# Routed mixture of experts behind clustered attention: last feed-forward step in halves, first expert item by high rows, logit sums a head earlier

**Profiler page.** One profiled execution on the slowest core, in us unless ns is written; L12 is line 12 of the kernel. 1 busy time (PEld: TensorE's weight loads), 2 busy tenths in 40 slices (PEclk: granted clock), 3 DMA queues, 4 the chain that ended last, 5 costly groups with the idle time before them and its releaser, 6 DMA issues.

```text
span 834.6 us, 13743 instructions
## 1 busy us (share of the span) xinstructions
PE 804.2 (96%) x4370; PEld 681.0 (82%) x4371; DVE 450.1 (54%) x795; ACT 383.4 (46%) x757; POOL 347.0 (42%) x343
## 2 busy tenths in 40 slices
PE   7999999999999948999999999999999999999995
PEld 4899999999999836888888888888888888888884
DVE  5688888888888875212212212335445444555452
ACT  3788888888888845222223223212223322332222
POOL 6436654354642118678857857766000100010001
PEclk9999999999999977999999999999999999999999
DMA  4344433324111147699859859665000100010001
GB/s 108 99 118 155 121 97 101 116 66 128 48 49 35 57 131 241 217 373 327 293 201 335 269 201 349 256 227 177 1 1 1 50 1 1 0 51 1 1 0 51
DMA packets 45428, 105.43 MB, mean 126 GB/s; under 512 B 5200, under 2 KB 12880, under 8 KB 44368
## 3 DMA queue, kind: packets, MB, share of 16 engines
q1 hardware_dynamic: 29584, 60.92, 22.1%
q0 software_dynamic: 15808, 44.04, 15.8%
HBM read 92.37 MB, written 6.29 MB: 118 GB/s over the span
## 4 chain that ended last, share of the span: by engine, by line
PE 93%; ACT 3%; DVE 2%; DMA 1%; issue 1%; POOL 0%; POOLq 0%; SPq 0%; DVEq 0%
PE ps L1468 16%; PE ps L1511 15%; PE ps L1435 13%; PE ps L1455 13%; PE ps L1256 7%; PE ps L1272 4%; PE ps L1242 4%; PE ps L1243 4%; PE ps L1270 4%; PE ps L1284 3%; PE ps L1196 2%; PE ps L1445 2%; PE ps L1216 2%; PE ps L1207 1%; PE ps L1177 1%; PE ps L1413 1%
## 5 line engine op out<-in xcount | busy, mean ns | idle before, releaser
L396 POOL TENSOR_TENSOR weights<-raw_w,weights 128x2048 fp32r<-128x2048 f32 x34 | 157.2, 4627 | 47.7 <-DMA weights<-in_moe_w 35.6
L1511 PE MATMUL ps<-weights,g_t 128*128 128x512 f32 x576 | 140.8, 394 | 0.8 <-DVE g_t L1122 0.8
L1468 PE MATMUL ps<-y_t,weights 128*128 128x512 f32 x576 | 139.6, 391 | 0.0
L1511 PEld LDWEIGHTS ps<-weights,g_t 128*128 128x128 f32 x576 | 107.3, 188 | 25.1 <-DVE g_t L1122 2.1
L1468 PEld LDWEIGHTS ps<-y_t,weights 128*128 128x128 f32 x576 | 108.1, 188 | 24.0 <-POOL weights L396 0.2
L1435 PE MATMUL ps<-weights,x_t 128*128 x456 | 112.2, 402 | 1.7 <-DVE x_t L1088 1.7
L927 DVE TENSOR_TENSOR p_t<-ps,p_t 128x384 fp32r<-128x384 f32 x192 | 98.9, 551 | 27.5 <-ACT p_t L629 27.1
L567 POOL DMA_INDIRECT out<-y_sb,order_u x12 | 11.8, 982 | 236.9 <-ACT y_sb L778 235.1
L1455 PE MATMUL ps<-weights,h_t 128*128 x456 | 109.4, 395 | 0.3 <-DVE h_t L1094 0.3
L1435 PEld LDWEIGHTS ps<-weights,x_t 128*128 128x128 f32 x456 | 85.9, 192 | 20.2 <-issue 2.3
L762 ACT ACTIVATE ps<-g_a,half 128x512 f32<-128x512 f32 x48 | 33.2, 692 | 145.9 <-DVE g_b L1117 145.9
(11 more groups left out here) (178 smaller groups left out, 1080.4 us busy)
## 6 DMA issues: line engine op xcount, KB each, us to landing
raw_w<-in_moe_w SPq DMA_DIRECT2D x32, 1024.0 KB, 6.4
weights<-in_moe_w POOLq DMA_DIRECT2D x28, 1024.0 KB, 9.2
qk_t<-qk_t SPq DMA_DIRECT2D x32, 192.0 KB, 2.6
raw_w<-in_moe_w_in SPq DMA_DIRECT2D x4, 1024.0 KB, 6.1
weights<-in_moe_w_in POOLq DMA_DIRECT2D x4, 1024.0 KB, 7.8
raw_w<-in_moe_w_out SPq DMA_DIRECT2D x4, 1024.0 KB, 7.4
weights<-in_moe_w_out POOLq DMA_DIRECT2D x4, 1024.0 KB, 11.7
raw<-in_q SPq DMA_DIRECT2D x16, 192.0 KB, 2.8
```

What stands on the lines that cost most here:

```text
L396: pool.tensor_tensor(weights[:, unit % 2, 1, c * CHUNK:(c + 1) * CHUNK], low_chunk(unit, c), high_chunk(unit, c).bitcast(F32), ALU.subtrac ...
L1468: last = mm(ps[:, UP_BANKS[n % 2], :], wi[:, a, k, f * P:(f + 1) * P], y_ts[g % 2][:, b, k, :], start=(k == 0 and j == 0), stop=(k == KC - ...
L1511: last = mm(ps[:, t, :], g_t[:, n % 2, a, t * P:(t + 1) * P], wo[:, b, f, :], start=(f == 0 and j == 0), stop=(f == FC2 - 1 and j == 2))
```

**Starting point.**

| what | value |
|---|---|
| time, median of 3 | 832.93 us (832.7 to 833.83) |
| the profiled execution's own time | 836.38 us |
| its span | 834.6 us |
| PE busy | 804.2 us, 96% |
| DVE busy | 450.1 us, 54% |
| ACT busy | 383.4 us, 46% |
| POOL busy | 347.0 us, 42% |
| mean granted clock of TensorE | 0.984 |

**Computes.**

```python
def _attn_ref(q, k, v, centroids):          # 2 batches, 8 heads, 768 rows, head size 64
    ...
    mask = q_assign[:, :, :, None] == k_assign[:, :, None, :]
    scores = np.where(mask, scale * np.matmul(q, k.transpose(0, 1, 3, 2)), -1000000000.0)
    ...
    return np.matmul(attn, v)

def _moe_ref(x, w_gate, w_output_gate, w1, w2):   # x 1536 x 512, 8 experts, F 1024
    e_idx = np.argmax(x @ w_gate, axis=1)
    ...
        h = np.maximum(x[mask] @ w1[e], 0.0)
        out[mask] = gate_w[mask, None] * eom[mask, e, None] * (h @ w2[e])

def _moe2_ref(x, w_in, w_out):              # hidden size 2048
    h = x @ w_in
    g = np.where(h >= 1, h, np.where(h <= -1, 0.0, (h + 1) ** 2 / 4))
    return g @ w_out
```

**Modification.** The last of the 48 steps of the final stage is made in two halves of 256 tokens, in banks 7 and 5, with semaphores of their own, and the down products of its last two steps are ordered by tile. The first half of the first item's hidden products begins when the high part of its rows is there, with the products that need the low part last. The six sums of the first batch's logits stand in the head before the last, three in each of two steps.

```diff
@@ -73,7 +73,9 @@
 ZEROS = NT // 2
 IDLE_BANK = 3
 WARM = (11, 11, 9)
-LAST_DOWNS = ((14, (0, 1, 2)), (15, (0,)), (14, (3,)), (15, (1, 2, 3)))
+LAST = GROUPS * 16 - 1
+HALF_BANKS = (7, 5)
+LAST_DOWNS = tuple((f, (t,)) for t in range(GROUP) for f in (14, 15))
 PIECES = 4
 PIECES_AT = (2, 4, 8, 10)
 CHUNK_AT = (3, 4, 7, 9)
@@ -255,6 +257,8 @@
         yt_done, yth_done, ytl_done = sem("yt_done"), sem("yth_done"), sem("ytl_done")
         f_done, over_done, sq_done, last_done = sem("f_done"), sem("over_done"), sem("sq_done"), sem("last_done")
         g_done, gh_done, gl_done = sem("g_done"), sem("gh_done"), sem("gl_done")
+        up_half, over_half, sq_half, g_half = sem("up_half"), sem("over_half"), sem("sq_half"), sem("g_half")
+        gh_half, gl_half = sem("gh_half"), sem("gl_half")
         f2_done, acc_done, o_done, stored = sem("f2_done"), sem("acc_done"), sem("o_done"), [sem(f"stored{u}") for u in range(2)]
 
         block = ctx.enter_context(nc.Block())
@@ -757,10 +761,12 @@
             for i in range(ITEMS - 3, ITEMS):
                 item(i, i % 2, i // 2, False, ITEMS - 1 - i)
 
-            def square_and_high(n):
+            def square(n):
                 act.wait_ge(over_done, 2 * (n + 1))
                 act.activation(ps[:, UP_BANKS[n % 2], :], g_a[:, n % 2, :], ACT.Square, bias=half[:], scale=0.5)\
                     .then_inc(sq_done, 1)
+
+            def high(n):
                 act.wait_ge(g_done, n + 1)
                 if n >= 2 and (n - 2) % FC2 == FC2 - 1:
                     act.wait_ge(acc_done, GROUP * (n // FC2))
@@ -768,6 +774,30 @@
                     act.wait_ge(f2_done, n - 1 - (n - 2) // FC2)
                 act.activation(g_t[:, n % 2, 0, :], ps[:, UP_BANKS[n % 2], :], ACT.Copy).then_inc(gh_done, 1)
 
+            def square_half(a):
+                c = slice(a * BANK // 2, (a + 1) * BANK // 2)
+                act.wait_ge(over_half, 2 * (a + 1))
+                act.activation(ps[:, HALF_BANKS[a], 0:BANK // 2], g_a[:, LAST % 2, c], ACT.Square, bias=half[:], scale=0.5)\
+                    .then_inc(sq_half, 1)
+
+            def high_half(a):
+                c = slice(a * BANK // 2, (a + 1) * BANK // 2)
+                act.wait_ge(g_half, a + 1)
+                act.wait_ge(f2_done, LAST - 1 - (LAST - 2) // FC2)
+                act.activation(g_t[:, LAST % 2, 0, c], ps[:, HALF_BANKS[a], 0:BANK // 2], ACT.Copy).then_inc(gh_half, 1)
+
+            def square_and_high(n):
+                square(n)
+                high(n)
+
+            def last_steps():
+                square(LAST - 1)
+                square_half(0)
+                high(LAST - 1)
+                high_half(0)
+                square_half(1)
+                high_half(1)
+
             def outputs(g):
 
                 for t in range(GROUP):
@@ -779,6 +809,9 @@
 
             for g in range(GROUPS):
                 for f in range(FC2):
+                    if g * FC2 + f == LAST - 1:
+                        last_steps()
+                        break
                     square_and_high(g * FC2 + f)
                     if g == 0 and f == 0:
                         act.wait_ge(y_added, ITEMS)
@@ -902,13 +935,14 @@
                                              rsum[:, 1, c].unsqueeze(2).broadcast_to([P, HALF, width]), ALU.mult)
                 last.then_inc(norm_done, 1)
 
-            def sum_logits(tiles, b, heads=H):
+            def sum_logits(tiles, b, heads=H, signal=True):
 
                 dve.wait_ge(spread_done, SPREAD if b else BH)
                 for c in tiles:
                     last = dve.tensor_reduce(glog[:, c, b], glog_h[:, c, b, 0:heads].rearrange("p h e -> p e h"),
                                              AX.X, ALU.add)
-                last.then_inc(glog_done, 1)
+                if signal:
+                    last.then_inc(glog_done, 1)
 
             def attend(h, u, first, ahead):
                 un = 1 - u
@@ -938,8 +972,8 @@
                     if s == 5 and ahead >= 2:
                         highest_label(h + 2)
                         one_hot(h + 2)
-                    if s == 2 and ahead == 0:
-                        sum_logits(range(QT), 0)
+                    if s in (4, 5) and ahead == 1:
+                        sum_logits(range((s - 4) * HALF, (s - 3) * HALF), 0, H, s == 5)
                     if s == 3 and ahead == 0:
                         dve.wait_ge(norm_done, 2 * h)
                         sum_logits(range(HALF, QT), 1, H - 1)
@@ -1108,19 +1142,63 @@
                 dve.tensor_tensor(y_ts[g % 2][:, 1, k, :], ps[:, ROWS_BANKS[g][k % 2], :], y_ts[g % 2][:, 0, k, :].bitcast(F32),
                                   ALU.subtract).then_inc(ytl_done, 1)
 
-            def split_gelu(n):
+            def clamp_gelu(n):
                 h_ps = ps[:, UP_BANKS[n % 2], :]
                 dve.wait_ge(f_done, n + 1)
                 if n >= 2:
                     dve.wait_ge(gl_done, n - 1)
                 dve.tensor_scalar(g_a[:, n % 2, :], h_ps, -1.0, 1.0, ALU.max, ALU.min).then_inc(over_done, 1)
                 dve.tensor_scalar(g_b[:, n % 2, :], h_ps, -1.0, 0.0, ALU.add, ALU.max).then_inc(over_done, 1)
+
+            def add_gelu(n):
+                h_ps = ps[:, UP_BANKS[n % 2], :]
                 dve.wait_ge(over_done, 2 * (n + 1))
                 dve.wait_ge(sq_done, n + 1)
                 dve.tensor_tensor(h_ps, h_ps, g_b[:, n % 2, :], ALU.add).then_inc(g_done, 1)
+
+            def low_gelu(n):
                 dve.wait_ge(gh_done, n + 1)
-                dve.tensor_tensor(g_t[:, n % 2, 1, :], h_ps, g_t[:, n % 2, 0, :].bitcast(F32),
+                dve.tensor_tensor(g_t[:, n % 2, 1, :], ps[:, UP_BANKS[n % 2], :], g_t[:, n % 2, 0, :].bitcast(F32),
                                   ALU.subtract).then_inc(gl_done, 1)
+
+            def split_gelu(n):
+                clamp_gelu(n)
+                add_gelu(n)
+                low_gelu(n)
+
+            def half_columns(a):
+                return slice(a * BANK // 2, (a + 1) * BANK // 2)
+
+            def clamp_half(a):
+                c, u = half_columns(a), LAST % 2
+                dve.wait_ge(up_half, a + 1)
+                if a == 0:
+                    dve.wait_ge(gl_done, LAST - 1)
+                dve.tensor_scalar(g_a[:, u, c], ps[:, HALF_BANKS[a], 0:BANK // 2], -1.0, 1.0, ALU.max, ALU.min).then_inc(over_half, 1)
+                dve.tensor_scalar(g_b[:, u, c], ps[:, HALF_BANKS[a], 0:BANK // 2], -1.0, 0.0, ALU.add, ALU.max).then_inc(over_half, 1)
+
+            def add_half(a):
+                c, u = half_columns(a), LAST % 2
+                dve.wait_ge(over_half, 2 * (a + 1))
+                dve.wait_ge(sq_half, a + 1)
+                dve.tensor_tensor(ps[:, HALF_BANKS[a], 0:BANK // 2], ps[:, HALF_BANKS[a], 0:BANK // 2], g_b[:, u, c], ALU.add).then_inc(g_half, 1)
+
+            def low_half(a):
+                c, u = half_columns(a), LAST % 2
+                dve.wait_ge(gh_half, a + 1)
+                dve.tensor_tensor(g_t[:, u, 1, c], ps[:, HALF_BANKS[a], 0:BANK // 2], g_t[:, u, 0, c].bitcast(F32),
+                                  ALU.subtract).then_inc(gl_half, 1)
+
+            def last_steps():
+                clamp_gelu(LAST - 1)
+                clamp_half(0)
+                add_gelu(LAST - 1)
+                add_half(0)
+                clamp_half(1)
+                low_gelu(LAST - 1)
+                low_half(0)
+                add_half(1)
+                low_half(1)
 
             def item(i, u, k, first, ahead):
                 evac_ht(i)
@@ -1423,17 +1504,22 @@
 
             def hidden(i, u, first):
                 base = unit_base(i, 0)
-                pe.wait_ge(xtl_done, i + 1)
-                if not first:
+                if first:
+                    pe.wait_ge(xth_done, 1)
+                else:
+                    pe.wait_ge(xtl_done, i + 1)
                     pe.wait_ge(relu_done, 2 * i)
+                by_row = [(k, a, b) for k in range(KC) for a, b in ((0, 0), (0, 1), (1, 0))]
+                by_half = sorted(by_row, key=lambda term: term[1])
                 for n in range(F // BANK):
                     if first and n == 1:
                         item_xt(1, 1, 0, False)
-                    for k in range(KC):
+                    for j, (k, a, b) in enumerate(by_half if first and n == 0 else by_row):
+                        if first and n == 0 and j == 2 * KC:
+                            pe.wait_ge(xtl_done, 1)
                         w = k * F + n * BANK
-                        for j, (a, b) in enumerate(((0, 0), (0, 1), (1, 0))):
-                            last = mm(ps[:, n, :], x_t[:, u, a, k, :], flat[:, bass.ds(base + (b * UNIT + w), BANK)],
-                                      start=(k == 0 and j == 0), stop=(k == KC - 1 and j == 2))
+                        last = mm(ps[:, n, :], x_t[:, u, a, k, :], flat[:, bass.ds(base + (b * UNIT + w), BANK)],
```

(15 more changed lines are left out.)

**Forecast.** The prediction took TensorE (96% busy) to bound the kernel; tail -1.8, first item -0.7 and sums +0.3 gave -2.2 us, 830.7. It predicted 830.8 us, 8 times in 10 between 829.8 and 832.2.

**After the run.** Change in run time: -0.23%.

| | before | after |
|---|---|---|
| median | 833.31 us (10 runs) | 831.55 us (10 runs) |
| ratio, 95% interval | | 0.9977 (0.9968 to 0.9985) |
| profiled execution's own time | 836.38 us | 832.5 us |
| its span | 834.6 us | 830.7 us |
| mean granted clock of TensorE | 0.984 | 0.988 |

What follows compares the result with a forecast made beforehand.

Steps and rivals of the forecast that it cites:

- three terms: Whole kernel: the tail 1.8 us less, the first item 0.7 us less, the sums 0.3 us more.
- 24 half-width matmuls: Tail: the last up product as 24 matmuls of 256 columns, estimated at 0.13 us each, 3.05 us in all.
- The rival: Tail: weight loads hold 256-column matmuls at 0.19 us, 1.4 us more; with the sums' full cost 832.9 us; no chance of its own.
- the last scatter would be bound by its own tile: Tail: tiles finish 1.4 us apart, so the last scatter starts at about 826.95 instead of 828.80, 1.8 us less.
- TensorE goes gapless: Tail: low halves arrive before they are wanted, so TensorE loses its 0.82 us wait and finishes at 826.0.
- The halves' readiness: Tail: the last step's low halves ready at about 820.0 and 821.4 us, wanted at 821.2 and 824.
- the first item's products would start about 0.7 us earlier: First item: products wait for the high rows' copy (315.66), not the low rows (316.45); the twelve slow ones start earlier.
- what follows is a gapless TensorE stretch: 0.7 us less: After the first item's early products: TensorE runs without gaps, so the whole earlier start is won, 0.7 us.
- The sums: Last two attention heads: moving six reductions (1.75 us) from the last head to the one before costs net 0.3 us.
- Both terms: Sums: about 0.3 us delays the last head's split; moved, they push the head before's transposes by perhaps 0.6 us.

**Why the time fell by 1.9 us, and what the prediction had right.**

The main cause is the tail: the last step made in halves together with the last down products taken tile by tile. With that part alone changed the kernel took 832.62 us beside 833.75. Its last scatter, the DMA that stores the last finished tile, starts 15.59 us after the up products (the first of a step's two sets of products) of the last two steps begin, as in the changed kernel, where it was 17.03: 1.44 us. The logit sums give back 0.3 us. The first item's part is worth something like 0.3 us, which is not told from nothing. -1.44 + 0.3 - 0.3 is -1.4, inside the measured interval of -1.2 to -2.7; no run accounts for the 0.5 us by which the measured 1.9 exceeds it.

- The forecast of 830.8 us, 2.1 under the 832.9 then known for the kernel before, held: 831.55 measured beside 833.31, 0.23% faster. That the whole change came so close to it, 1.9 us, is in part luck, as two of its three terms (1.8 us for the tail, 0.7 for the first item) were too large by the parts' own traces.
- That TensorE's 24 half-width matmuls would cost about 3.05 us, with no penalty for their weight loads, was right in kind and a little too high (2.87 to their successor). The Trainium skill, in "TensorE: Matmul & The Clock Gate", section "Back-to-back issue gap", gives N/2.4 + 2.5 ns for a single warm matmul, 109 ns for 256 columns and 216 for 512. This case's traces, with a weight load to every matmul, show 120 (2.87 us for 24) and 227 (2.72 us for 12), each some 11 ns more. The rival, that the weight load's 0.19 us record holds each matmul, fell: the loads' records are as long here, and the matmuls start 0.120 us apart all the same.
- That the last scatter would be bound by its own tile was right in kind and too large in size: 1.8 us forecast, 1.44 measured. The step that failed is "TensorE goes gapless". The high part of the last step goes into the operand slot that the down products of the step two before it still read, so ScalarE's copy waited 2.23 us for them, and the low part and TensorE (0.30 us) behind it. The halves' readiness was counted by VectorE's and ScalarE's own times, without that slot: counted from the start of the last two steps' up products the first low half was forecast at 8.2 us and was there at 9.43. That is read from the waits of the trace; no run freed the slot. The other 0.1 us of the 0.4 lies in small terms, such as 1.01 us from TensorE's end to the last scatter where 0.95 was reckoned.
- The tail's gain needs both of its parts to be whole. With the last step in halves but the old order of the down products TensorE had no wait at all, and the last scatter came after 16.09 us, 0.94 us of the gain, as GpSimd spaces scatters by 1.28 us and the first tile was done late; the kernel took 833.1 us beside 833.75, which is not told from no change. With the order by tile but no halves TensorE waited 2.19 us, the last scatter came after 17.33 us, and the kernel took 834.92 us beside 833.99.
- That the first item's products would start about 0.7 us earlier was right (0.8 measured, from 1.71 to 0.91 us after the copy of the high rows); "what follows is a gapless TensorE stretch: 0.7 us less" failed. With that part alone changed the kernel took 833.46 us beside 833.75, not told from no change. Two things stand between. The granted clock is 0.50 there (the 1.2 GHz level) and rises 4.1 to 7.8 us after the same copy; among kernels whose products start alike to 0.01 us it still differs by 3.2 us, so their start does not set it alone. Work begun 0.8 us earlier at half clock is 0.4 us of work at full clock, and where traces are compared at an equal rise of the clock the second item's hidden products begin some 0.45 us earlier with the change, an estimate from three traces. And in four of the eight traces (the kernels before and after and six variants), that of the changed kernel among them, the next stage was held by ScalarE: its copy of the first item's hidden rows stood behind the cast of a weight chunk that waited for its DMA. With that cast moved behind the item the wait (0.74 us) was gone; the time, 831.41 us beside 833.99, may be half a microsecond better still, which its interval leaves open.
- The traces of the kernels before and after alone would have seemed to confirm the 0.7 us: from the copy of the first item's high rows to the second item's hidden rows they differ by 0.77 us. But with the tail alone changed the same stretch, in code like that before, came out 2.0 us shorter than in the trace before.
- The sums were forecast at 0.3 us more and cost 0.31 with that part alone changed (18.97 to 19.28 us from a row maximum ahead of them to the last head's logits). The chain of waits of the kernel before had 1.67 us of sums in it, but taking them out gave back only about 0.2 us, as the split behind them then waited for ScalarE. In the head before, VectorE had at most 0.5 us of room in either step for two lots of 0.93, and that head ended 0.49 us later. Both terms were forecast somewhat larger (0.3 and 0.6), and their difference came out.
- Open: what the first item's part is worth in the time of the whole kernel, whether its earlier products also bring the clock's rise forward, where the 0.5 us beyond the parts' sum comes from, and what held ScalarE's copy of the second item's high rows for 1.2 us in the trace with the cast moved.

**What to carry to other kernels.**

When the last work is copied out in pieces through an engine with a fixed cost per piece, the end is set by the first piece's finish plus that spacing as much as by the last product: here splitting the last dependent step brought 0.94 us by itself and 1.44 with the products ordered by piece, while the order without the split lost 0.30. Before counting on an earlier operand, list every wait of its producer, the free slot of its buffer included, and every instruction ahead of its consumer on an in-order engine. A stage whose clock and DMA landings move by microseconds between executions needs more than one trace of unchanged code before a difference in it is read as a gain.

**What the runs showed of the hardware.**

- The granted clock rose from 0.50 to 1.00 at 4.1 to 7.8 us after the same instruction, in kernels of two kinds, each of whose work there starts alike to 0.01 us; at 22 to 26 us of the kernel it dipped to 0.50 for some 3 us in two of eight traces, and the trace before lost 1.4 us by it beside that after. The Trainium skill, in "TensorE: Matmul & The Clock Gate", section "What's actually happening", says that the gate's observation runs freely and does not restart with the kernel, and that the transition point therefore varies by ±500 ns. The traces agree that it varies; by how much the measurement decides, and here the rise is spread over 3.7 us.
- An indirect DMA of a 128-row tile takes GpSimd 0.97 us and 0.30 us of issue, a period of 1.28 us wherever a scatter had not to wait for its tile; from the last one's start to the end of the span it was 5.75 to 5.81 us in all eight traces.
- The fourth weight chunk's cast, waiting for its DMA, began 12.1 to 14.5 us after the same copy in the seven kernels that have it in the same place.
